# A two-layer fp32 network behind linear attention on one NeuronCore: the dense stage's input halves prepared a block ahead, outputs two slices behind across blocks, gate logits from a split gate matrix

## Chip, core and metric

One NeuronCore of a Trainium2 chip runs the whole program in one launch. The metric is device microseconds per execution, lower is better; a figure for a kernel is the median of several executions.

## What is computed

The reference has three stages, all in fp32. The middle one, called the dense stage here, is where the change lies.

```python
def _attn_ref(q, k, v, w_phi):            # batch 8, heads 8, seq 576, head_dim 64, 128 features
    ...                                    # linear attention with exp features, gives x [4608, 512]

def _moe_ref(x, w_in, w_out):             # dense stage: w_in [512, 2048], w_out [2048, 512]
    h = x @ w_in
    g = h * np.cos(h)
    return (g @ w_out).astype(np.float32)

def _moe2_ref(x, modality_id, w_gate, modality_bias, w1, w2):   # 8 experts, w1 [8,512,1024]
    logits = x @ w_gate + modality_bias[modality_id]
    e_idx = np.argmax(logits, axis=1)
    ...                                    # softmax weight of the chosen expert
    for e in range(E):
        h = np.maximum(x[mask] @ w1[e], 0.0)
        out[mask] = gate_w[mask, None] * (h @ w2[e])
```

## The kernel before

**Split matmuls.** TensorE multiplies fp32r operands in one pass. To keep fp32 accuracy, each large operand is split into a high half (the value rounded to fp32r by a copy) and a low half (the value minus the high half), and a product is the sum of three matmuls: high by high, high by low, low by high. Plain fp32 matmuls are used only for transposes and, before the change, for the gate logits.

**Dense stage.** The 4608 rows are 9 blocks of 512 columns (of x transposed); the 2048 hidden features are 16 slices `f` of 128. For a block and a slice there are two pieces of TensorE work: `hidden(i, f)` (12 matmuls, four 128-row chunks of x by three products, into one of three `ps_h` banks) and `outputs(i, f)` (12 matmuls, four row tiles by three products, accumulated over all 16 slices in four `ps_y` banks). Between them each slice passes a chain of elementwise work on two engines:

- ScalarE: `turns` = h scaled and rounded (L809, from `ps_h`);
- VectorE: subtract the rounding constant (L944), `angle` = h minus turns times 2 pi in two steps (L949, L952), absolute value (L957);
- ScalarE: sine (L817), which gives the cosine of h;
- VectorE: `g` = h times cosine (L963);
- ScalarE: `g_hi`, the high half (L799);
- VectorE: `g_lo`, the low half (L934). `outputs(i, f)` needs it.

All engines run their own instruction stream in program order; semaphores connect them. TensorE issues `outputs(i, f-2)` after `hidden(i, f)`, so a slice's chain has about two slices of time. At a block's end `outputs(i, 14)`, `hidden(i+1, 0)` and `outputs(i, 15)` follow each other.

**Beside the chain**, the same engines carry three other jobs in each block:

- the block's own x (1 MB, one DMA into `place`) is split into `x_hi` (ScalarE L782, two copies of 1024 columns) and `x_lo` (GpSimd L646 one half, VectorE L919 the other) in the last slice of the block before;
- an expert's weights are split, one 128x512 tile per slice: a load into `e_raw`, ScalarE's copy into `e_split[.., 0]` (L823), GpSimd's subtraction into `e_split[.., 1]` (L677), a store;
- the rows of the block before, `x2` (copied out of `ps_y` in slice 0 by ScalarE L792/L793 and VectorE L929/L930), are stored, transposed by TensorE one 128-feature chunk `c` at a time into the bank `ps_t` (L692, `x2_transpose`, slices 2, 4, 6, 8), copied by ScalarE into `x2T` (L775), multiplied by `gate_w` in plain fp32 into the same bank (L697, `logit_product`, slices 3, 5, 7, 9) and added up by VectorE in `logitsT` (L844/L847, `add_logits`, behind `g` of the same slice). At slice 10 the logits are transposed back (L704, `logits_turn`), at slice 11 VectorE picks the expert (`choose`, small instructions L869 to L880) and at slice 12 counts (`count`, L885).

Transposes and products share `ps_t`, so chunk `c+1` is transposed only when chunk `c` has been added (`logit_added`). After the last block the logits of block 8 are made once more in a short tail.

The three lists that place this in the slices, and the wait that ties a transpose to the addition before it:

```python
TRANSPOSE_AT = [2 + 2 * c for c in range(KD)]
PRODUCT_AT = [3 + 2 * c for c in range(KD)]
TURN_AT = 2 * KD + 2
...
wait(pe, logit_added, (KD + 1) * i + c)
```

Of the kernel before, what the change touches and what calls it, by code (L numbers as in the profile page):

```python
# [7 lines left out]
def attention_then_two_moe_layers(  # L8
# [29 lines left out]
    P = 128  # L38
# [37 lines left out]
    with ctx:  # L76
# [424 lines left out]
        with ExitStack() as a:  # L501
# [9 lines left out]
            x_hi = sb("x_hi", [P, KD, BLK], F32R)  # L511
            x_lo = sb("x_lo", [P, KD, BLK], F32R)
            turns = [sb(f"turns{i}", [P, BLK]) for i in range(2)]
            angle = [sb(f"angle{i}", [P, BLK]) for i in range(2)]
            g = [sb(f"g{i}", [P, BLK]) for i in range(2)]
            g_hi = [sb(f"g_hi{i}", [P, BLK], F32R) for i in range(3)]
            g_lo = [sb(f"g_lo{i}", [P, BLK], F32R) for i in range(3)]
            x2 = sb("x2", [P, BT, DM])
            x2T = sb("x2T", [P, DM])
            logitsT = sb("logitsT", [P, BLK])  # L520

            x2_flat = x2[:, :, :].rearrange("p j d -> p (j d)")
# [8 lines left out]
            numbers_i = x2_flat[:, free:free + N_ALL].bitcast(I32)  # L531
            biased = sb("biased", [P, BT, NE])
            top4 = sb("top4", [P, BT])
            e_raw = [sb(f"e_raw{i}", [P, 512]) for i in range(2)]
# [8 lines left out]
            xlo_dve = sem("xlo_dve")  # L543
            h_done = sem("h_done")
# [19 lines left out]
            x2T_copied = sem("x2T_copied")  # L564
# [21 lines left out]
            def blocks(eng, body):  # L586

                body(0, True, True)
                with eng.Fori(1, NBLK - 1) as i:
                    body(i, True, False)  # L590
                body(NBLK - 1, False, False)

            with nc.Block() as block:

                @block.sync
                def _(sp):
# [12 lines left out]
                    def store_x2(i):  # L609

                        sp.wait_ge(x2_act, i + 1)
                        sp.wait_ge(x2_dve, i + 1)
                        sp.dma_start(x2_blocks[i, :, :, :], x2[:, :, :]).then_inc(x2_stored, 16)

                    def body(i, split, first):
                        for f in range(PIECES):
                            if split:

                                wait(sp, elo_done, PIECES * i + f - 1)
                                src = w1_v[i, f // 2, f % 2, :, :] if f < W1P else w2_v[i, f - W1P, :, :]  # L620
                                sp.dma_start(e_raw[f % 2][:, :], src).then_inc(raw_in[f % 2], 16)
                            if f >= 2 and split:
                                store(i, f - 2)
                            elif f < 2 and not first:
                                store(i - 1, PIECES - 2 + f)
# [832 lines left out]
```

## Time and profile before

| | us |
|---|---|
| median of 3 executions | 1872.11 (1869.73 to 1874.26) |
| profiled execution, own time | 1869.81 |
| profiled execution, span of instructions | 1868.2 |
| first matmul of the dense stage, from the span's start | 448.55 |
| last matmul of the dense stage ends about | 1317.1 |

| engine | busy us | share of span |
|---|---|---|
| TensorE matmul (PE) | 1768.0 | 95% |
| VectorE (DVE) | 1138.9 | 61% |
| ScalarE (ACT) | 757.9 | 41% |
| GpSimd (POOL) | 393.2 | 21% |

The span is the time from the first to the last instruction; the execution's own time is 1.6 us longer. Matmuls are pipelined, so a matmul is shown with about 0.39 us though the next one starts 0.227 us after it: the pace is read from starts. A bracket behind a row gives the idle time of that engine before it and the instruction whose semaphore ended it.

### The profile page before, as it was taken

The page shows a single profiled execution, that of the slowest core. Times are in us where ns is not written, and L with a number is a line of the kernel's source. Part 1 is how long each engine was busy: PE and PEld are TensorE (multiplying, and loading weights), DVE is VectorE, ACT ScalarE, POOL GpSimd, SP SyncE. Part 2 cuts the span into 40 slices and gives each one's busy share as a digit, 9 for nine tenths or more (in the row PEclk, how much of TensorE's full clock was granted, in tenths as well). Part 3 has the DMA queues.
Part 4 walks back from the last instruction along what each step waited for, and adds up shares of the span by engine and source line. Part 5 has one row for each costly group of instructions (what it writes and reads, how often), then busy time and mean ns, then how long its engine had stood idle before and what let it go on. Part 6 is the DMA issues. An engine that isn't in the chain of part 4 may idle for free. (4 is left out here: it accounts for less than half of the span.)

```text
span 1868.2 us, 30416 instructions
## 1 busy us (share of the span) xinstructions
PE 1768.0 (95%) x9360; PEld 1421.7 (76%) x9361; DVE 1138.9 (61%) x1792; ACT 757.9 (41%) x1689; POOL 393.2 (21%) x516
## 2 busy tenths in 40 slices
PE   8999999996999999999999999999589999999997
PEld 7888888884777777777777777777468888888885
DVE  6888888885777777777777777676632222222222
ACT  6666766663444444444444444443111111111111
POOL 2222222221222222222222222200111221222121
PEclk9999999998999999999999999999889999999999
DMA  4434344432444343535353444410565115111510
GB/s 151 155 117 154 123 147 133 137 109 74 165 156 160 135 163 123 191 118 180 130 184 118 175 138 155 143 46 1 203 228 209 45 39 214 45 45 39 215 46 28
DMA packets 75924, 239.96 MB, mean 128 GB/s; under 512 B 9390, under 2 KB 9518, under 8 KB 70768
## 3 DMA queue, kind: packets, MB, share of 16 engines
q1 hardware_dynamic: 66928, 209.87, 32.2%
q0 software_dynamic: 8960, 29.63, 4.5%
q8 instruction: 20, 0.33, 0.1%
q14 instruction: 16, 0.13, 0.0%
HBM read 144.04 MB, written 96.21 MB: 129 GB/s over the span
## 5 line engine op out<-in xcount | busy, mean ns | idle before, releaser
L718 PE MATMUL ps_h<-x_hi,w_in_split 128*128 128x512 f32 x1152 | 389.5, 399 | 15.8 <-POOL x_lo L646 11.3
L732 PE MATMUL ps_y<-w_out_split,g_hi 128*128 128x512 f32 x1152 | 357.3, 391 | 11.7 <-DVE g_lo L934 11.7
L718 PEld LDWEIGHTS ps_h<-x_hi,w_in_split 128*128 128x128 f32 x1152 | 217.2, 189 | 93.8 <-issue 27.8
L677 POOL TENSOR_TENSOR e_split<-e_raw,e_split 128x512 fp32r<-128x512 f32 x128 | 165.5, 1293 | 578.2 <-ACT e_split L823 578.2
L732 PEld LDWEIGHTS ps_y<-w_out_split,g_hi 128*128 128x128 f32 x1152 | 214.6, 188 | 63.9 <-DVE g_lo L934 19.8
L817 ACT ACTIVATE angle<-angle,half_pi 128x512 f32<-128x512 f32 x144 | 104.3, 724 | 375.2 <-DVE angle L957 375.2
L718 PE MATMUL ps_h<-x_lo,w_in_split 128*128 128x512 f32 x576 | 225.6, 392 | 0.0
L732 PE MATMUL ps_y<-w_out_split,g_lo 128*128 128x512 f32 x576 | 224.5, 390 | 0.0
L1239 PE MATMUL ps_out<-w_sb,t_hi 128*128 x624 | 199.4, 400 | 1.8 <-DVE t_lo L1406 1.8
L1226 PE MATMUL ps_hid<-w_sb,r_hi 128*128 x624 | 175.6, 403 | 2.6 <-DVE r_lo L1386 1.7
L934 DVE TENSOR_TENSOR g_lo<-g,g_hi 128x512 fp32r<-128x512 f32 x144 | 130.6, 907 | 74.5 <-ACT g_hi L799 70.1
L963 DVE TENSOR_TENSOR g<-ps_h,angle 128x512 f32<-128x512 f32 x144 | 99.5, 691 | 104.9 <-ACT angle L817 104.9
L481 DVE RECIPROCAL rden<-rden 128x288 f32<-128x288 f32 x64 | 125.0, 1953 | 61.9 <-ACT rden L423 61.9
L338 PE MATMUL ps_kv<-vv,kp 128*128 128x128 f32 x1280 | 153.4, 275 | 0.0
L338 PEld LDWEIGHTS ps_kv<-vv,kp 128*128 128x128 f32 x1280 | 148.1, 192 | 0.0
L1226 PEld LDWEIGHTS ps_hid<-w_sb,r_hi 128*128 128x128 f32 x624 | 115.2, 190 | 28.6 <-issue 3.3
L1239 PEld LDWEIGHTS ps_out<-w_sb,t_hi 128*128 128x128 f32 x624 | 114.3, 188 | 26.9 <-issue 2.0
L1401 DVE TENSOR_SCALAR place<-ps_out,gates 128x512 f32<-128x512 f32 x39 | 29.3, 751 | 171.4 <-PE ps_out L1239 171.4
L1394 DVE TENSOR_SCALAR place<-ps_hid 128x512 f32<-128x512 f32 x39 | 27.0, 692 | 169.3 <-PE ps_hid L1226 169.3
L409 ACT ACTIVATE kp<-ps_k,place 128x128 f32<-128x128 f32 x288 | 109.3, 379 | 49.6 <-DVE place L455 24.7
L732 PEld LDWEIGHTS ps_y<-w_out_split,g_lo 128*128 128x128 f32 x576 | 108.1, 188 | 22.9
L1279 ACT ACTIVATE t_hi<-ps_t 128x512 fp32r<-128x512 f32 x78 | 42.4, 595 | 202.1 <-PE ps_t L1250 202.1
(167 smaller groups left out, 2928.3 us busy)
## 6 DMA issues: line engine op xcount, KB each, us to landing
expert_weights_split<-e_split SPq DMA_DIRECT2D x128, 512.0 KB, 3.8
w_sb<-expert_weights_split SPq DMA_DIRECT2D x40, 1024.0 KB, 5.9
e_raw<-in_moe_w SPq DMA_DIRECT2D x128, 256.0 KB, 3.0
vv<-in_v_pad SPq DMA_DIRECT2D x32, 640.0 KB, 3.9
place<-in_qk_t SPq DMA_DIRECT2D x16, 576.0 KB, 6.5
qk<-in_qk_t SPq DMA_DIRECT2D x16, 576.0 KB, 6.6
x_transposed<-room POOLq DMA_DIRECT2D x32, 288.0 KB, 6.1
place<-x_transposed SPq DMA_DIRECT2D x9, 1024.0 KB, 7.5
```

Of the source, the lines that this page charges most:

```text
L338: ins = nc.tensor.matmul(ps_kv[:, at:at + P], kp[mpar][:, (SPLIT - 1) * h + x, s, :], vv[mpar][:, SPLIT * h + x, :], start=(x == 0), stop= ...
L409: nc.scalar.activation(kp[p][:, at, 0, :], src, ACT.Exp, bias=k_neg[p][:, at:at + 1])
L481: nc.vector.reciprocal(rden[c][:, :], rden[c][:, :]).then_inc(rden_done, 1)
L677: nc.gpsimd.tensor_tensor(e_split[f % 2][:, 1, :], e_raw[f % 2][:, :], e_split[f % 2][:, 0, :].bitcast(F32), ALU.subtract).then_inc(elo_do ...
L718: ins = nc.tensor.matmul(ps_h[bank(f)][:, :], w, x[:, c, :], start=(c == 0 and w is hi and x is x_hi), stop=(c == KD - 1 and w is lo))
L732: ins = nc.tensor.matmul(ps_y[j][:, :], x, wout_s[:, f, s, :], start=(f == 0 and n == 0), stop=(f == FT - 1 and n == 2))
L817: nc.scalar.activation(angle[f % 2][:, :], angle[f % 2][:, :], ACT.Sin, bias=half_pi[:, 0:1], scale=-1.0).then_inc(cos_done, 1)
L934: nc.vector.tensor_tensor(g_lo[f % 3][:, :], g[f % 2][:, :], g_hi[f % 3][:, :].bitcast(F32), ALU.subtract).then_inc(glo_done, 1)
L963: nc.vector.tensor_tensor(g[b][:, :], ps_h[bank(f)][:, :], angle[b][:, :], ALU.mult).then_inc(g_done, 1)
L1226: ins = nc.tensor.matmul(ps_hid[h][:, :], x[:, c, :], w(2 * c + h, s), start=(c == 0 and n == 0), stop=(c == KD - 1 and n == 2))
L1239: ins = nc.tensor.matmul(ps_out[:, :], x[:, c, :], w_down(W1P + c, s), start=(c == 0 and n == 0), stop=(c == KF - 1 and n == 2))
L1279: nc.scalar.activation(t_hi[:, 4 * b:4 * b + 4, :].rearrange("p c r -> p (c r)"), ps_t2[b][:, :], ACT.Copy).then_inc(thi_done, 1)
```

## The change

The dense stage alone is changed.

- `x_hi` and `x_lo` exist twice. The next block's x is loaded at slice 2 straight into the free `x_lo` buffer and split in place, one chunk in each of the slices 5, 7, 9, 11: high half by ScalarE, low half by GpSimd (VectorE no longer takes part, except for block 0). A block's first `hidden` waits only for these.
- `outputs` of slices 14 and 15 move into slices 0 and 1 of the next block, so the distance of two slices holds across blocks. Rows are copied out of `ps_y` in slice 1.
- Space: `g` is written over `angle`, `g_hi`/`g_lo` have two buffers instead of three, `e_raw` is gone (the expert tile is loaded into `e_split[.., 1]` and subtracted in place; the next load waits for the store of that buffer), `x2` takes the place of the loaded x.
- Logits: the gate matrix is split once by GpSimd into `gate_s` (8 columns high, 8 columns low, 112 zero columns); a transposed chunk becomes `xt_hi` (ScalarE) and `xt_lo` (VectorE, new function `x2T_low`); the product is two fp32r matmuls, and `choose` adds the two groups of 8 with one more instruction. Transposes move to slices 3, 5, 7, 9, products to 4, 6, 8, 10, the turn to 11, `choose` to 12, `count` to 13. In VectorE's stream `x2T_low` stands at the product's slice and `add_logits` one slice later, both between the absolute value and `g`.

```diff
-            SET_UP_STEPS = 7
-            XP = 2
-            ROUTE_STEPS = 5 + BT
-            TRANSPOSE_AT = [2 + 2 * c for c in range(KD)]
-            PRODUCT_AT = [3 + 2 * c for c in range(KD)]
-            TURN_AT = 2 * KD + 2
+            SET_UP_STEPS = 6
+            ROUTE_STEPS = 6 + BT
+            SPLIT_AT = [5 + 2 * c for c in range(KD)]
+            POOL_FIRST = KD // 2
+            TRANSPOSE_AT = [3 + 2 * c for c in range(KD)]
+            PRODUCT_AT = [4 + 2 * c for c in range(KD)]
+            TURN_AT = 3 + 2 * KD
...
 # SyncE, in a slice f
-                                wait(sp, elo_done, PIECES * i + f - 1)
+                                wait(sp, e_stored[f % 2], 16 * (PIECES // 2 * i + f // 2))
-                                sp.dma_start(e_raw[f % 2][:, :], src).then_inc(raw_in[f % 2], 16)
+                                sp.dma_start(e_split[f % 2][:, 1, :].bitcast(F32), src).then_inc(raw_in[f % 2], 16)
+                            if f == 2 and split:
+                                load_x(i + 1, 1 - b)
+                            if f == 4 and not first:
                                 store_x2(i - 1)
...
 # GpSimd, in a slice f
-                            if f == PIECES - 1:
-                                split_rows(e + 1)
+                            if f in SPLIT_AT:
+                                split_rows(e + 1, 1 - b, SPLIT_AT.index(f))
...
 # TensorE
-                    def logit_product(i, c, rows=x2T, bank=ps_t, alone=True):
-                        pe.wait_ge(x2T_copied, KD * i + c + 1)
-                        nc.tensor.matmul(bank[0:NE, :], gate_w[:, c, :], rows[:, :],
-                                         start=(alone or c == 0), stop=(alone or c == KD - 1)).then_inc(logit_done, 1)
+                    def logit_product(i, c, rows=(xt_hi, xt_lo), bank=ps_t, alone=True):
+                        pe.wait_ge(xt_lo_done, KD * i + c + 1)
+                        for n, x in enumerate(rows):
+                            ins = nc.tensor.matmul(bank[:, :], gate_s[:, c, :], x[:, :],
+                                                   start=(n == 0 and (alone or c == 0)),
+                                                   stop=(n == 1 and (alone or c == KD - 1)))
+                        ins.then_inc(logit_done, 1)
...
-                    def body(i, split, first):
-                        if first:
-                            hidden(i, 0)
-                        for f in range(1, FT):
-                            hidden(i, f)
+                    def body(i, b, split, first):
+                        for f in range(FT):
+                            hidden(i, b, f, first)
                             if f >= 2:
                                 outputs(i, f - 2)
+                            elif not first:
+                                outputs(i - 1, FT - 2 + f)
...
-                        outputs(i, FT - 2)
-                        if split:
-                            hidden(i + 1, 0)
-                        outputs(i, FT - 1)
+                        if not split:
+                            outputs(i, FT - 2)
+                            outputs(i, FT - 1)
...
 # ScalarE, in a slice f, between turns and the sine
-                            if f == 0 and not first:
+                            if f == 1 and not first:
                                 copy_x2(i - 1)
-                            if f == FT - 1 and split:
-                                split_rows(i + 1)
+                            if not first and f in PRODUCT_AT:
+                                copy_x2T(i, PRODUCT_AT.index(f))
+                            if split and f in SPLIT_AT:
+                                split_rows(i + 1, 1 - b, SPLIT_AT.index(f))
...
 # VectorE
+                    def x2T_low(i, c, rows=(xt_hi, xt_lo), bank=ps_t):
+                        dve.wait_ge(xt_hi_done, KD * i + c + 1)
+                        nc.vector.tensor_tensor(rows[1][:, :], bank[:, :], rows[0][:, :].bitcast(F32),
+                                                ALU.subtract).then_inc(xt_lo_done, 1)
...
                             nc.vector.tensor_scalar(bits, bits, 0x7FFFFFFF, None, ALU.bitwise_and).then_inc(angle_done, 1)
-                            if f == 0 and not first:
-                                copy_x2(i - 1)
-                            if f == FT - 1 and split:
-                                split_rows(i + 1)
+                            if not first:
+                                if f == 1:
+                                    copy_x2(i - 1)
+                                if f in PRODUCT_AT:
+                                    x2T_low(i, PRODUCT_AT.index(f))
+                                if f - 1 in PRODUCT_AT:
+                                    add_logits(i, PRODUCT_AT.index(f - 1))
                             dve.wait_ge(cos_done, t + 1)
                             nc.vector.tensor_tensor(g[b][:, :], ps_h[bank(f)][:, :], angle[b][:, :], ALU.mult).then_inc(g_done, 1)
...
-                                if f in PRODUCT_AT:
-                                    add_logits(i, PRODUCT_AT.index(f))
```

The order of instructions at two places. First VectorE, in a block from 1 on, around the first logit product. Before, slices 3 and 4: chunk 0's logits are taken over (L844) behind `g` of slice 3.

```order
L957 TENSOR_SCALAR angle1<-angle1 128x512 [waits rest_done]
L963 TENSOR_TENSOR g1<-ps_h0,angle1 128x512 [waits cos_done]
L841 REGISTER_ALU
L844 COPY logitsT<-ps_t 8x512 [waits logit_done]
L934 TENSOR_TENSOR g_lo0<-g1,g_hi0 128x512 [waits ghi_done]
```

Now, slices 4 and 5: `xt_lo` (L879) and the taking over (L886) stand in front of `g`, behind the absolute value (L999) of slice 4 and of slice 5.

```order
L987 TENSOR_SCALAR turns0<-turns0 128x512 [waits scaled]
L991 SCALAR_TENSOR_TENSOR angle0<-turns0,ps_h1 128x512 [waits glo_done,turns_done]
L994 SCALAR_TENSOR_TENSOR angle0<-turns0,angle0 128x512 [waits part_done]
L999 TENSOR_SCALAR angle0<-angle0 128x512 [waits rest_done]
L878 REGISTER_ALU
L879 TENSOR_TENSOR xt_lo<-ps_t,xt_hi 128x512 [waits xt_hi_done]
L1008 TENSOR_TENSOR angle0<-ps_h1,angle0 128x512 [waits cos_done]
...
L999 TENSOR_SCALAR angle1<-angle1 128x512 [waits rest_done]
L886 COPY logitsT<-ps_t 128x512 [waits logit_done]
L1008 TENSOR_TENSOR angle1<-ps_h2,angle1 128x512 [waits cos_done]
```

The taking over thus moved from behind `g` to in front of it, and one slice later; the new `xt_lo` stands in the same slice as the product that reads it.

Second TensorE, at the end of slice 4 in the same block: the product now waits for `xt_lo_done` and stands in front of slice 5's `hidden`; before, at the end of slice 3, it waited for ScalarE's copy alone.

```order
L732 MATMUL ps_y3<-w_out_split,g_lo1 128x512
L696 ISA
L697 MATMUL ps_t<-x2T,gate_w 8x512 [waits x2T_copied]
L718 MATMUL ps_h1<-x_hi,w_in_split 128x512 [waits g_done]
```

```order
L764 MATMUL ps_y3<-w_out_split,g_lo0 128x512
L722 REGISTER_ALU [waits gate_lo]
L724 MATMUL ps_t<-xt_hi,gate_s 128x512 [waits xt_lo_done]
L724 MATMUL ps_t<-xt_lo,gate_s 128x512
L751 MATMUL ps_h2<-x_hi1,w_in_split 128x512 [waits g_done]
```

The first fence is before, the second is now: the place in the slice is the same, the engine waited for is another, and one fp32 matmul has become two of fp32r.

## Rows read from the trace of the kernel before

**Rows 1.** TensorE's timeline, first matmul of `hidden` slice 0, blocks 3 and 4.

```profile
734.08 0.50 PE L718 MATMUL ps_h<-x_hi,w_in_split 128*128 128x512 f32 x1
...
830.80 0.49 PE L718 MATMUL ps_h<-x_hi,w_in_split 128*128 128x512 f32 x1
```

**Rows 2.** Windows over one block: us, then busy us (count) by engine, clock, DMA.

```profile
638.00:735.00 97.00, 95.50 (x415) 74.03 (x414) 70.62 (x115) 43.06 (x72) 23.09 (x17) 1.00 0.44 151
```

**Rows 3.** TensorE's timeline: slice starts in block 0; slices 8 and 9, block 3.

```profile
462.45 0.39 PE L718 MATMUL ps_h<-x_hi,w_in_split 128*128 128x512 f32 x1
...
467.89 0.39 PE L718 MATMUL ps_h<-x_hi,w_in_split 128*128 128x512 f32 x1
...
781.37 0.50 PE L718 MATMUL ps_h<-x_hi,w_in_split 128*128 128x512 f32 x1
...
784.23 0.62 PE L732 MATMUL ps_y<-w_out_split,g_hi 128*128 128x512 f32 x2
...
786.96 0.60 PE L692 MATMUL ps_t<-ident,x 128*128 128x128 f32 x4
787.31 0.48 PE L718 MATMUL ps_h<-x_hi,w_in_split 128*128 128x512 f32 x1
...
793.91 0.50 PE L718 MATMUL ps_h<-x_hi,w_in_split 128*128 128x512 f32 x1
```

**Rows 4.** ScalarE's and VectorE's timeline in that slice 8, where the chain waits for TensorE.

```profile
784.43 0.60 ACT L809 ACTIVATE turns<-ps_h 128x512 f32<-128x512 f32 x1 [1.51 <-PE ps_h L718]
...
785.06 0.43 DVE L944 TENSOR_SCALAR turns<-turns 128x512 f32<-128x512 f32 x1 [1.08 <-ACT turns L809]
...
786.24 0.69 DVE L952 SCALAR_TENSOR_TENSOR angle<-turns,angle 128x512 f32<-128x512 f32 x1
786.97 0.43 DVE L957 TENSOR_SCALAR angle<-angle 128x512 int32<-128x512 int32 x1
788.18 0.69 DVE L963 TENSOR_TENSOR g<-ps_h,angle 128x512 f32<-128x512 f32 x1 [0.79 <-ACT angle L817]
```

**Rows 5.** Groups by tile: VectorE's PSUM minus SBUF into fp32r, last stage.

```profile
L1406 DVE TENSOR_TENSOR t_lo<-ps_t,t_hi x78: 678/686/692, 1372.9 to 1850.1; 128x512 fp32r<-128x512 f32 x78
```

**Rows 6.** TensorE's timeline: a restart behind a wait.

```profile
731.23 0.73 PE L732 MATMUL ps_y<-w_out_split,g_hi 128*128 128x512 f32 x2 [0.60 <-DVE g_lo L934]
```

**Rows 7.** VectorE's and GpSimd's timeline in slice 15 of block 3.

```profile
828.98 2.31 DVE L952 SCALAR_TENSOR_TENSOR angle<-turns,angle 128x512 f32<-128x512 f32 x1
...
828.33 2.41 POOL L646 TENSOR_TENSOR x_lo<-place,x_hi 128x1024 fp32r<-128x1024 f32 x1 [1.00 <-ACT x_hi L782]
```

**Rows 8.** VectorE's timeline: `g` of slices 11 to 14, block 3.

```profile
806.65 0.69 DVE L963 TENSOR_TENSOR g<-ps_h,angle 128x512 f32<-128x512 f32 x1 [0.79 <-ACT angle L817]
...
813.12 0.69 DVE L963 TENSOR_TENSOR g<-ps_h,angle 128x512 f32<-128x512 f32 x1 [0.79 <-ACT angle L817]
...
820.02 0.69 DVE L963 TENSOR_TENSOR g<-ps_h,angle 128x512 f32<-128x512 f32 x1 [0.79 <-ACT angle L817]
...
825.47 0.69 DVE L963 TENSOR_TENSOR g<-ps_h,angle 128x512 f32<-128x512 f32 x1 [0.79 <-ACT angle L817]
```

**Rows 9.** Timeline of the dense stage's start: ScalarE and TensorE.

```profile
445.01 2.00 ACT L782 ACTIVATE x_hi<-place 128x1024 fp32r<-128x1024 f32 x2 [7.33 <-PEq L206]
...
448.55 0.79 PE L718 MATMUL ps_h<-x_hi,w_in_split 128*128 128x512 f32 x1 [11.30 <-POOL x_lo L646]
```

**Rows 10.** The page's DMA issues: count, KB each, median us to landing.

```profile
expert_weights_split<-e_split SPq DMA_DIRECT2D x128, 512.0 KB, 3.8
...
e_raw<-in_moe_w SPq DMA_DIRECT2D x128, 256.0 KB, 3.0
```

**Rows 11.** TensorE's timeline at the stage's start, and a window over the tail.

```profile
449.14 0.63 PE L718 MATMUL ps_h<-x_lo,w_in_split 128*128 128x512 f32 x1
449.57 1.05 PE L718 MATMUL ps_h<-x_hi,w_in_split 128*128 128x512 f32 x2
...
1317.00:1329.00 12.00, 6.79 (x29) 2.54 (x28) 3.77 (x13) 3.36 (x6) 0.00 (x0) 1.00 0.24 89
```

More of the change, by code:

```diff
@@ L530, in attention_then_two_moe_layers @@
             free += RT * NE
-            numbers_i = x2_flat[:, free:free + N_ALL].bitcast(I32)
+            numbers_i = turns[1][:, 0:N_ALL].bitcast(I32)
             biased = sb("biased", [P, BT, NE])
             top4 = sb("top4", [P, BT])
-            e_raw = [sb(f"e_raw{i}", [P, 512]) for i in range(2)]
             e_split = [sb(f"e_split{i}", [P, 2, 512], F32R) for i in range(2)]
@@ L820, in body @@
                                 act.wait_ge(raw_in[f % 2], 16 * (PIECES // 2 * i + f // 2 + 1))
[L822 to L829 removed]
+                                nc.scalar.activation(e_split[f % 2][:, 0, :], e_split[f % 2][:, 1, :].bitcast(F32),
+                                                     ACT.Copy).then_inc(ehi_done, 1)
+                        if not split:
+                            g_high(i, FT - 1)
+                    act.sem_inc(xt_hi_done, KD)
+                    act.wait_ge(x_in, 16)
+                    for c in range(KD):
+                        split_first(c)
                     blocks(act, body)
@@ L942, in body @@
                                 g_low(i, f - 1)
+                            elif not first:
+                                g_low(i - 1, FT - 1)
                             dve.wait_ge(scaled, t + 1)
@@ L972, in body @@
                                     count(i)
-                        g_low(i, FT - 1)
+                        if not split:
+                            g_low(i, FT - 1)
+                    dve.sem_inc(xt_lo_done, KD)
                     dve.sem_inc(logit_added, KD + 1)
                     dve.sem_inc(routed4, ROUTE_STEPS)
-                    split_rows(0)
+                    for c in range(0, KD, 2):
+                        split_first(c)
                     blocks(dve, body)
                     copy_x2(NBLK - 1)
+                    for c in range(KD):
+                        if c >= 2:
+                            dve.wait_ge(logit_done, KD * NBLK + c - 1)
+                        x2T_low(NBLK, c, ((xt_hi, xt_lo), (g_hi[0], g_lo[0]))[c % 2], (ps_t, ps_h[0])[c % 2])
                     dve.wait_ge(logit_done, KD * (NBLK + 1))
                     dve.sem_inc(logit_added, KD - 1)
-                    cp(logitsT[0:NE, :], ps_h[1][0:NE, :]).then_inc(logit_added, 1)
+                    cp(logitsT[:, :], ps_h[1][:, :]).then_inc(logit_added, 1)
                     choose(NBLK, ps_h[2])
```

206 lines of the change are left out of this document (112 added, 94 removed).

## The prediction

> **What bounds the kernel now.** I read three views in this order: the windows over one block, TensorE's timeline by slices, then the timelines of ScalarE and VectorE over the same slices. The windows say that in a block TensorE is busy for 95.50 of 97 us at full clock, VectorE for 70.62, ScalarE for 43.06 [rows 2]: this stage is TensorE's, and little idle time is left to win. A block takes 96.72 us, from one first matmul to the next [rows 1].
>
> The slices say what the 96.7 us consist of. A plain slice, 24 matmuls, takes 5.44 us, so 0.227 us a matmul; a slice whose end holds four transposes takes 5.94, one whose end holds a plain fp32 logit product 6.60 [rows 3]. Sixteen slices are 87.0, four transposes 4 x 0.50 = 2.0, the turn of the logits, also four transposes, 0.5, four products 4 x 1.16 = 4.6: 94.2 us. The other 2.5 us are stalls at the block's border, where `outputs` of slices 14 and 15 wait for `g_lo` and the first `hidden` for `x_lo`.
>
> The chain of elementwise work is the second bound. Where nothing holds it up, it takes 5.45 us a slice (`g` to `g`, the last two of [rows 8]), no faster than TensorE's 5.44. What delays it is therefore made good only in slices where TensorE has more than 24 matmuls to do. And where TensorE is the slower one, the chain waits for it: in slice 8, `outputs` began at 784.23 and `turns` at 784.43, and the absolute value (L957) began at 786.97 and ended at 787.40 [rows 3, 4]. TensorE had finished that `outputs` and gone on to the next work at 786.96. This half microsecond is what the prediction rests on.
>
> **The change part by part.** *Border.* The 2.5 us of stalls go: x is split long before, and `outputs` of slices 14 and 15 come two slices behind. TensorE's matmuls are only moved.
>
> *Product.* Two fp32r matmuls, 2 x 0.227 = 0.45 us, in place of 1.16: four times 0.7 us less. Work of a block on TensorE is then 87.0 + 2.0 + 0.5 + 1.8 = 91.3 us. Were this all, the block would win 5.4 us.
>
> *Wait for `xt_lo`.* But the product at the end of slice f needs `xt_lo`, and VectorE makes it in the same slice f, behind the absolute value of slice f. That work starts only when `hidden(f)` is complete. By the slice above, the absolute value ends at 787.40. The subtraction is of a form that the last stage has, PSUM minus SBUF to fp32r, 128x512, at 0.69 us [rows 5]: 788.09, and some 0.05 to wake TensorE. TensorE is ready at 786.96, so it stands still for 1.19 us, with `hidden(f+1)` and everything else queued behind the product. A restart costs about 0.11 more (the first pair after a wait takes 0.73 us against 0.62 [rows 3, 6]). That is 1.30 us, four times a block: 5.2. Bounds: 0 if VectorE comes early enough, which the order of its stream excludes as long as `turns` waits for `hidden`; 1.4 if `xt_lo` is slowed.
>
> *Wait for the addition.* `add_logits` goes to the same place one slice later, in front of `g`; the transpose of the next chunk, at the end of that slice, waits for it, since both use `ps_t`; for the last chunk the turn waits. It is a 128x512 instruction too and I take the same 0.69, so again 1.30 us. In the four slices 5, 7, 9, 11 something is added: GpSimd splits a chunk of x there. [Rows 7] show what such a subtraction does to L952, which reads two SBUF tiles: GpSimd ran from 828.33 to 830.74, L952 began at 828.98 and ended at 831.29, 0.55 us after GpSimd. Half that work, 1.2 us, would begin when ScalarE has done `turns` and a copy, in the slice above near 785.6, and end near 786.8; L952 begins at 786.24 [rows 4], would end at 787.35 instead of 786.93, and delay the absolute value by 0.4 to 0.45. So 1.75 us, four times: 7.0. Bounds: 0.45 less each if GpSimd misses L952, up to 0.3 more if it is later.
>
> *Lateness carried to slice 4.* `choose` and `count` lengthen the chain: `g` of slice 11 to `g` of slice 12 takes 6.47, the next 6.90, against 5.45 [rows 8], 2.5 us in all, and now 0.2 more for the added instruction. The copies of `x2` (two of 0.69) stand where VectorE has 0.78 us free before `g` [rows 4]: 0.6 more. Slices 14 to 2 give nothing back, slice 3 gives 0.5. So the chain comes to slice 4 late by 2.5 + 0.2 + 0.6 - 0.5 = 2.8. The distance of two slices, 10.9 us, hides that from `outputs`. The first product has no such slack: it waits for `xt_lo` of its own slice, and all the lateness appears there. I take 2.5; bounds 0 and 3.3.
>
> *What hides.* ScalarE's added copies (four for `xt_hi`, four of x) fall into its wait before the sine (785.03 to 787.40 in [rows 4]). The expert tile's load now waits for a store: some 2.2 us from ScalarE's copy to the store (an estimate: 0.6 for the copy, 1.2 for GpSimd's part, 0.4 between), 3.8 for the store to land, 3.0 for the load [rows 10], 9.0 in all, under the 10.9 of two slices; the two 1 MB transfers at slices 2 and 4 could push one load past that, by up to 1 us a block, which would join the lateness. SyncE's queue has nothing else behind them. GpSimd is at 23 us a block and has room.
>
> **Sum.** A block from 1 to 7: 91.3 + 5.2 + 7.0 + 2.5 = 106.0 against 96.7, 9.3 more, times 7: 65. Block 8 splits neither experts nor x: 91.3 + 8 x 1.30 + about half the lateness, 1.2, against 94.2 (no border behind it): 8.7 more. Block 0 loses the stall at its end, 2.0 less. At the start the first matmul came 3.5 us after ScalarE's first copy [rows 9]; by quarters it needs 0.5 for a copy, 0.7 for VectorE and the wake-up, 2.2 less. The tail's chain gains a subtraction and loses slower products, 0. In all 65 + 8.7 - 2.0 - 2.2 = 69.5 on the profiled execution's 1869.8, or 1939.3. The median of the runs stands 2.3 above that execution: **1942 us**.
>
> **Rivals.** *Half of it (1911 us).* The waits come, but GpSimd misses L952 and the lateness is absorbed before slice 4: 4.3 us less in each of 7 blocks and 1.2 in the last, 31 less. For it: lateness of 2.8 assumes that nothing between slices 14 and 3 gives way. Against: a chain of 5.45 us against a slice of 5.44.
>
> *The waits do not arise (1827 us).* If VectorE reached `xt_lo` and the addition 1.2 us earlier in the slice, before `outputs(f-2)` ends, TensorE would never see them: 5.4 us less in each of 7 blocks, 2.9 in block 8, 2.0 and 2.2 at block 0, 45 less on 1872. It decides at one point: whether the absolute value plus one instruction ends within 2.73 us of the start of `outputs`. [Rows 3, 4] put it at 3.86. For it speaks that TensorE's share of 95.50 in 97 leaves the products as pure savings, and that before the change the same bank was handed back and forth with hardly a wait, since a product read a copy made the slice before.
>
> *The clock falls (above 1956 us).* TensorE would idle eight times a block. At the lower of its two levels a matmul takes 0.43 us, as at the stage's start (449.14 to 449.57), against 0.227 at 2.4 GHz; a fifth of a block's 384 matmuls at that level would be 77 x 0.2 = 16 us more per block, some 2065 us. Against: over the tail the clock was 1.00 with TensorE busy for 6.79 of 12 us [rows 11]. The Trainium skill (TensorE: Matmul & The Clock Gate, "A second HAM failure mode: psum-queue depth-cycling") says that frequent short idling between groups of matmuls can make the clock swing between its levels; by that rule this case would be the likely one, but the window over the tail does not bear it out.
>
> *In between (1868 to 1905 us)*: only the products or only the transposes wait.
>
> **How the numbers follow.** Chances: the forecast with its bounds (1920 to 1956) 0.70; half of it 0.13; in between 0.06; no waits 0.08; clock 0.03. A range of 1905 to 1956 takes the first two, 0.83; its upper end has 14 us for loads that come late and for slower restarts. A measurement here tells about 0.2% from no change. Slower by more: 0.70 + 0.13 + 0.03 + 0.04 = 0.90; within it 0.02; faster 0.08.
>
> **What would show it.** Right: idle time of TensorE before the product, ended by `xt_lo`, and before transposes and turn, ended by the addition, over 1 us each, 32 of either kind; the longest at slice 4; slices of about 7.2 and 7.7 us from 4 to 11 and of 5.44 elsewhere; L952 stretched in slices 5, 7, 9, 11; TensorE's busy time lower by some 20 us. Wrong: a block near 91 us, or `xt_lo` ending before `outputs` does.

## The result, and the profile after

The changed kernel takes **1950.88 us** (median of 4 executions, 1949.41 to 1951.38) against 1871.62 for the kernel before on the same chip: ratio 1.0421, 95% interval 1.0403 to 1.0439. The forecast was 1942, its range ended at 1956. In the profiled execution the dense stage runs from 448.82 to 1396.9, 948.1 us; before it was 868.6. The 79.5 us are nearly the whole difference of the spans, 1949.6 against 1868.2.

The page of the changed kernel, TensorE first, shows almost the same busy time as before, over a longer span:

```profile
PE 1767.7 (91%) x9360; PEld 1441.5 (74%) x9361; DVE 1159.0 (59%) x1829; ACT 764.0 (39%) x1707; POOL 417.3 (21%) x544
```

TensorE's timeline gives the block period, first matmul of `hidden` slice 0 in blocks 4 and 5; it answers to [rows 1]:

```profile
862.26 0.39 PE L751 MATMUL ps_h<-x_hi,w_in_split 128*128 128x512 f32 x1
...
968.81 0.39 PE L751 MATMUL ps_h<-x_hi,w_in_split 128*128 128x512 f32 x1
```

That is 106.55 us, against 96.72. The periods of blocks 1 to 7 are 108.5, 106.8, 108.8, 106.55, 108.7, 106.5, 105.3: those of blocks 1, 3 and 5 are about 2 longer than the ones behind them. The list of waits says what TensorE stands for (line, releaser, us in total, times, longest). Before the change it had none of these:

```profile
PE ps_t L724 <- DVE xt_lo L879: 46.3, 32, 3.3
PE ps_t L718 <- DVE logitsT L889: 22.4, 16, 1.5
...
PE ps_t L733 <- DVE logitsT L889: 11.2, 8, 1.5
PE ps_t L718 <- DVE logitsT L886: 11.1, 8, 1.5
```

64 waits, 32 of each kind, 91 us: 46.3 before products, 44.7 before transposes and the turn. Where they stand is seen in TensorE's timeline from slice 4 to slice 8 of block 3 (L751 begins a slice, L724 is the product, L718 the transposes):

```profile
777.46 0.48 PE L751 MATMUL ps_h<-x_hi,w_in_split 128*128 128x512 f32 x1
...
786.52 0.50 PE L724 MATMUL ps_t<-xt_hi,gate_s 128*128 128x512 f32 x1 [3.33 <-DVE xt_lo L879]
...
787.09 0.57 PE L751 MATMUL ps_h<-x_hi,w_in_split 128*128 128x512 f32 x1
...
795.78 0.66 PE L718 MATMUL ps_t<-ident,place 128*128 128x128 f32 x4 [1.45 <-DVE logitsT L886]
...
796.19 0.48 PE L751 MATMUL ps_h<-x_hi,w_in_split 128*128 128x512 f32 x1
...
802.85 0.50 PE L724 MATMUL ps_t<-xt_hi,gate_s 128*128 128x512 f32 x1 [0.94 <-DVE xt_lo L879]
...
803.42 0.40 PE L751 MATMUL ps_h<-x_hi,w_in_split 128*128 128x512 f32 x1
...
810.92 0.48 PE L751 MATMUL ps_h<-x_hi,w_in_split 128*128 128x512 f32 x1
```

Slices 4 to 7 take 9.63, 9.11, 7.22 and 7.50 us. Slice 6 is as forecast, slice 7 takes 0.2 less. Slice 4 has the long wait. Slice 5 is 1.6 longer than slice 7, though its wait is no longer: its `hidden` takes 4.3 us (787.09 to 791.43, where `outputs` begins) in place of 2.7. The windows show why (us, then busy us (count) by engine, granted clock, DMA; the first window answers to [rows 2]):

```profile
638.00:735.00 97.00, 85.24 (x370) 67.99 (x370) 65.36 (x100) 40.56 (x70) 24.57 (x19) 0.98 0.38 141
...
789.00:792.00 3.00, 3.00 (x11) 2.35 (x11) 0.05 (x1) 0.37 (x1) 0.00 (x0) 0.74 0.48 192
795.00:803.00 8.00, 6.28 (x29) 4.97 (x30) 5.28 (x10) 3.73 (x7) 1.29 (x1) 1.00 0.26 99
```

After TensorE stood still for 3.33 us its clock was granted at 0.74 over 789 to 792: the lower of its two levels (1.2 and 2.4 GHz) for part of it. Over 795 to 803, with waits of 1.45 and 0.94, it was 1.00.

GpSimd's and VectorE's timelines show the subtraction in slice 5 that stretches VectorE's second angle step (L994; L952 before), as [rows 7] did, and behind it the addition for which the transposes wait:

```profile
792.82 1.30 POOL L659 TENSOR_TENSOR x_lo<-x_lo,x_hi 128x512 fp32r<-128x512 f32 x1 [4.32 <-ACT x_hi L812]
...
793.44 1.23 DVE L994 SCALAR_TENSOR_TENSOR angle<-turns,angle 128x512 f32<-128x512 f32 x1
...
795.04 0.68 DVE L886 COPY logitsT<-ps_t 128x512 f32<-128x512 f32 x1
```

In blocks 3 and 5 the excess of 2.2 us shows on VectorE, at `g_lo` of slice 15. It is the first instruction behind the loop's jump back (the loop's body is now two blocks long: 1 and 2, 3 and 4, 5 and 6):

```profile
761.05 0.69 DVE L975 TENSOR_TENSOR g_lo<-angle,g_hi 128x512 fp32r<-128x512 f32 x1 [2.94 <-issue]
```

`g_lo` begins after 2.94 us (2.79 at block 5) for which the trace names no releaser; elsewhere it is 0.70, and that ended by `g_hi`. Block 1 has no jump before it. Its excess stands in slices 2, 4 and 5 (6.03, 10.02 and 9.65, against 5.44, 9.81 and 8.53 in block 4), in slice 5 because the clock was low for longer there.

### The profile page after: what moved, and what is told of

It is laid out like the page before. It is cut to its first block and busy times, and to the rows that moved or that the text cites. A ratio compares the mean times of both kernels' runs of the same rounds, so it can differ in the third digit from the quotient of the medians.

```text
span 1949.6 us, 30170 instructions
## 1 busy us (share of the span) xinstructions
PE 1767.7 (91%) x9360; PEld 1441.5 (74%) x9361; DVE 1159.0 (59%) x1829; ACT 764.0 (39%) x1707; POOL 417.3 (21%) x544
## 5 line engine op out<-in xcount | busy, mean ns | idle before, releaser
L751 PE MATMUL ps_h<-x_hi,w_in_split 128*128 128x512 f32 x1152 | 390.7, 401 | 9.8 <-DVE x_lo L961 9.2
L701 POOL TENSOR_TENSOR e_split<-e_split 128x512 fp32r<-128x512 f32 x128 | 165.6, 1294 | 544.9 <-ACT e_split L858 544.9
L751 PEld LDWEIGHTS ps_h<-x_hi,w_in_split 128*128 128x128 f32 x1152 | 221.8, 193 | 58.3 <-DVE x_lo L961 9.6
L751 PE MATMUL ps_h<-x_lo,w_in_split 128*128 128x512 f32 x576 | 228.8, 397 | 0.0
L975 DVE TENSOR_TENSOR g_lo<-angle,g_hi 128x512 fp32r<-128x512 f32 x144 | 133.6, 928 | 93.8 <-ACT g_hi L830 87.4
L844 ACT ACTIVATE turns<-ps_h 128x512 f32<-128x512 f32 x144 | 84.9, 590 | 144.5 <-PE ps_h L751 144.4
L1008 DVE TENSOR_TENSOR angle<-ps_h,angle 128x512 f32<-128x512 f32 x144 | 99.5, 691 | 69.3 <-ACT angle L854 69.3
L987 DVE TENSOR_SCALAR turns<-turns 128x512 f32<-128x512 f32 x144 | 60.6, 421 | 117.3 <-ACT turns L844 117.3
L751 PEld LDWEIGHTS ps_h<-x_lo,w_in_split 128*128 128x128 f32 x576 | 111.1, 193 | 22.7
```

What stands on the lines that cost most here:

```text
L701: nc.gpsimd.tensor_tensor(e_split[f % 2][:, 1, :], e_split[f % 2][:, 1, :].bitcast(F32), e_split[f % 2][:, 0, :].bitcast(F32), ALU.subtrac ...
L751: ins = nc.tensor.matmul(ps_h[bank(f)][:, :], w, x[:, c, :], start=(c == 0 and w is hi and x is x_hi[b]), stop=(c == KD - 1 and w is lo))
L844: nc.scalar.activation(turns[f % 2][:, :], ps_h[bank(f)][:, :], ACT.Copy, bias=ROUND, scale=1 / (2 * math.pi)).then_inc(scaled, 1)
L975: nc.vector.tensor_tensor(g_lo[f % 2][:, :], g[f % 2][:, :], g_hi[f % 2][:, :].bitcast(F32), ALU.subtract).then_inc(glo_done, 1)
L1008: nc.vector.tensor_tensor(g[b][:, :], ps_h[bank(f)][:, :], angle[b][:, :], ALU.mult).then_inc(g_done, 1)
```

## The experiments

All kernels below compute everything. The first four ask whether the waits stand by themselves; the medians of the kernel before, on the same chip, are 1872.25 for these.

**All three kinds half a slice later.** TensorE issues product, transposes and turn between `hidden(f+1)` and `outputs(f-1)`:

```diff
                             hidden(i, b, f, first)
+                            if not first:
...
+                                if f - 1 in PRODUCT_AT:
+                                    logit_product(i, PRODUCT_AT.index(f - 1))
+                                if f - 1 in TRANSPOSE_AT:
+                                    x2_transpose(i, TRANSPOSE_AT.index(f - 1))
+                                if f == TURN_AT + 1:
+                                    logits_turn(i)
                             if f >= 2:
                                 outputs(i, f - 2)
...
-                                if f in PRODUCT_AT:
-                                    logit_product(i, PRODUCT_AT.index(f))
...
```

> Edit: TensorE's body issues the logit product, the transposes and the turn not behind outputs(f-2) of slice f but half a slice later, between hidden(f+1) and outputs(f-1); nothing else changes. Theory A (TensorE waits only because these matmuls are queued too early, 2.7 us before their operands are made): the 91 us of waits on xt_lo and on the addition go, TensorE's clock keeps its upper level in slice 5 and gives back another 8 x 1.5 = 12 us, so about 1951 - 103 = 1848 us, block period 92 to 95. Rival B (the elementwise chain with its added instructions is itself longer than a slice, and TensorE's waits only show it): slices 4 to 11 keep 7.2 to 7.7 us, block period 104 or more, 1935 us or more.

Measured: **1835.07 us**, ratio to before 0.9805 (0.9789 to 0.9822). The waits on the addition are gone from the list, those on `xt_lo` in the blocks are 1.9 us in all. Block periods are 91.5 to 93.7. The chain was never too slow; its results were asked for half a slice too early. Theory B falls. The gain, 116 us, is 13 more than theory A's 103, which took the idle time of the list as the cost: by the slices 4 to 11 of blocks 1 to 8, less their work, the waits cost 109 us and the clock 9.

**Only the products later.**

> Edit: only the four logit products go half a slice later; transposes and turn stay behind outputs. Theory A (each wait stands by itself): the waits on xt_lo (46 us in all, 32 of them) go, those on the addition stay (45 us), the clock drop behind the 3.3 us wait goes: 1951 - 46 - 12 = 1893 us. Rival B (what makes slice 4's wait 3.3 us long is lateness of the chain, which has to be paid once a block at the first place where TensorE waits in the same slice): the transposes of slice 5 now wait 3 us or more, the clock falls behind them instead, and only 32 x 1.2 = 38 us go: 1913 us.

Measured: **1889.71 us**, 1.0088 (1.0070 to 1.0107), with executions from 1885.94 to 1893.84. Its list of waits of TensorE:

```profile
PE ps_t L718 <- DVE logitsT L887: 15.9, 8, 2.2
PE ps_t L718 <- DVE logitsT L890: 15.1, 16, 1.0
```

Its timeline of TensorE, slice 5 of block 3:

```profile
775.00 0.66 PE L718 MATMUL ps_t<-ident,place 128*128 128x128 f32 x4 [2.17 <-DVE logitsT L887]
```

And its window behind that wait, the granted clock third from the end:

```profile
775.00:778.00 3.00, 3.00 (x11) 2.50 (x12) 1.70 (x2) 1.25 (x3) 1.28 (x1) 0.66 0.30 97
```

The time is nearer to A, but B is seen too: the slice-5 wait has grown to 2.2 us, and the clock falls behind it (0.66), now in slice 6, where the starts of `hidden` spread over 3.9 to 4.2 us instead of 2.5 in blocks 1 to 7. What makes up for it is something neither theory had counted: the product now stands ahead of `outputs` in the slices of the transposes, so TensorE comes to those 0.45 later, and the later waits for the addition are 1.0 instead of 1.5. Lateness and clock drop follow the long wait, whichever instruction it stands before.

**Only transposes and turn later.**

> Edit: only the transposes and the turn go half a slice later; the products stay behind outputs. Theory A (each wait stands by itself): the waits on the addition (22.4 + 11.1 + 11.2 = 45 us) go, slice 4's 3.3 us wait and the clock drop behind it stay: 1906 us. Rival B (TensorE's waits for the addition were what let the chain catch up): the products of slices 6, 8 and 10 now wait longer than 1.2 us, by the 0.5 to 0.7 us that the addition puts into the chain, 1918 to 1925 us.

Measured: **1899.24 us**, 1.0150 (1.0133 to 1.0167), as A said, some 7 us better. The products wait as long as ever, not longer as B said, and nothing waits on the addition:

```profile
PE ps_t L724 <- DVE xt_lo L880: 46.1, 32, 3.4
```

**GpSimd's subtraction earlier.**

```diff
+                            if split and f in SPLIT_AT:
+                                split_rows(i + 1, 1 - b, SPLIT_AT.index(f))
                             act.wait_ge(h_done, t + 1)
...
-                            if split and f in SPLIT_AT:
-                                split_rows(i + 1, 1 - b, SPLIT_AT.index(f))
```

> Edit: ScalarE copies the chunk of x (x_hi) ahead of its wait for hidden(f) instead of behind turns(f), so that GpSimd's subtraction in slices 5, 7, 9 and 11 runs some 3 us earlier; nothing else moves. Theory A (GpSimd's subtraction stretches VectorE's second angle step, and TensorE's wait for the addition carries all of that): the step falls from about 1.2 to 0.69 us in those slices, the waits on the addition get 0.4 us shorter, 28 x 0.4 = 11 us: 1940 us. Rival B (the stretch is absorbed): the step is short but the time stays within 3 us of 1951.

Measured: **1937.82 us**, 13.1 below the changed kernel's 1950.88. In its list the waits on the addition are 30.0 us instead of 44.7:

```profile
PE ps_t L718 <- DVE logitsT L889: 15.0, 16, 0.9
...
PE ps_t L733 <- DVE logitsT L889: 7.5, 8, 0.9
PE ps_t L718 <- DVE logitsT L886: 7.5, 8, 0.9
```

In the timelines of GpSimd and VectorE, the two no longer meet in slice 5:

```profile
785.31 1.58 POOL L659 TENSOR_TENSOR x_lo<-x_lo,x_hi 128x512 fp32r<-128x512 f32 x1
...
790.13 0.69 DVE L994 SCALAR_TENSOR_TENSOR angle<-turns,angle 128x512 f32<-128x512 f32 x1
```

14.7 us over 28 places is 0.53 us each. Theory A holds.

**The change without its split gate** (before: 1871.90). The product is again one fp32 matmul, a slice behind its transposes, and the addition stands behind `g` again:

```diff
-                        pe.wait_ge(xt_lo_done, KD * i + c + 1)
-                        for n, x in enumerate(rows):
-                            ins = nc.tensor.matmul(bank[:, :], gate_s[:, c, :], x[:, :],
...
+                        pe.wait_ge(xt_hi_done, KD * i + c + 1)
+                        nc.tensor.matmul(bank[0:NE, :], gate_w[:, c, :], rows[0][:, :],
```

> Edit: the change without its split gate. x double-buffered and split a block ahead and every slice's outputs two slices behind stay; the logit product is again one plain fp32 matmul of x2T, issued a slice behind its transposes, added behind g. Theory A (the border part of the change is worth what the stalls at the border cost, and only the split gate loses): a block is 16 x 5.44 + 4 x 0.50 + 0.5 + 4 x 1.16 = 94.2 against 96.7, 7 x 2.5 + 2 (block 0) = 20 us less than before, 1852 us. Rival B (what the border no longer waits for is late elsewhere, as the lateness of the elementwise chain and the copies of the layer's output): 96 to 97 us a block, 1865 to 1875 us.

Measured: **1853.63 us**, 0.9900 (0.9884 to 0.9917), as A said. Blocks 4, 6 and 7 take 94.2 (block 4 by its first matmul and the next block's), blocks 3 and 5, behind the jump, 96.0 and 95.6:

```profile
820.56 0.39 PE L748 MATMUL ps_h<-x_hi,w_in_split 128*128 128x512 f32 x1
...
914.77 0.39 PE L748 MATMUL ps_h<-x_hi,w_in_split 128*128 128x512 f32 x1
```

So the border part is worth 18 us by itself. The 79 us that the whole change loses are the split gate's: as it is placed, it costs 97.

**The loop written out**, in the changed kernel and in the kernel with all three half a slice later:

```diff
-                with eng.Fori(0, (NBLK - 3) // 2) as n:
+                for n in range((NBLK - 3) // 2):
```

> Edit: the changed kernel with its loop over pairs of blocks written out; the order on every engine is the same. Theory A (VectorE's 2.9 us of idle time in slice 15, for which nothing in the trace is named, is the jump back of the loop, and it makes blocks 1, 3 and 5 take 108.7 in place of 106.5): all blocks 106.5 or less, 3 x 2.2 = 6.5 us less, 1944 us. Rival B (it is the fetching of instructions, which a longer program does too): idle stretches of that kind in every block, 1951 us or more.

> Edit: products, transposes and turn half a slice later, and the loop over pairs of blocks written out. Theory A (the jump back costs blocks 1, 3 and 5 what they take above 91.55 there: 92.8, 93.65, 93.24): 5 us less than with the loop, 1830 us. Rival B (fetching in a longer program): 1835 us or more.

Measured: **1941.91 us** (9.0 less) and **1828.07 us** (7.0 less than 1835.07; ratio to before 0.9768, 0.9752 to 0.9785). In the first of the two, VectorE's timeline shows `g_lo` of slice 15 without the idle time, and `count` (L928) as one row of four additions:

```profile
753.65 1.02 DVE L975 TENSOR_TENSOR g_lo<-angle,g_hi 128x512 fp32r<-128x512 f32 x1 [0.70 <-ACT g_hi L830]
...
846.99 1.87 DVE L928 TENSOR_TENSOR room<-room 128x8 f32<-128x8 f32 x4
```

In the changed kernel, with its loop, the same `count` is (VectorE's timeline, block 3):

```profile
854.25 1.28 DVE L928 TENSOR_TENSOR room<-room  x1
855.78 0.17 DVE L928 TENSOR_TENSOR room<-room  x1 [0.25 <-DVE room L928]
...
856.62 0.17 DVE L928 TENSOR_TENSOR room<-room  x1 [0.25 <-DVE room L928]
```

Both theories A hold for blocks 3 and 5: 105.8 in place of 108.8 and 108.7, in the better kernel 91.3 in place of 93.65 and 93.24. For block 1 they do not: it still takes 107.4 and 92.7 (108.5 and 92.8 with the loop), so its excess is not the jump's. And more comes than the jump: `count` takes 1.87 us instead of 2.54 (854.25 to 856.79), since in the loop some 0.25 us pass before each of its last three additions.

The kernel before jumps back too, once a block, with one block in its body. There the first instruction behind the jump, `turns` of slice 0, has 0.31 us of idle time before it, ended by ScalarE (VectorE's timeline):

```profile
738.54 0.43 DVE L944 TENSOR_SCALAR turns<-turns 128x512 f32<-128x512 f32 x1 [0.31 <-ACT turns L809]
```

So the 2.9 us are new with the loop over pairs of blocks; what in that loop takes them, no run here shows. Blocks 2 to 7 take 105.8 with the loop written out. In the better kernel they take 91.27, as its first matmuls of blocks 5 and 6 show:

```profile
902.45 0.39 PE L751 MATMUL ps_h<-x_hi,w_in_split 128*128 128x512 f32 x1
...
993.73 0.39 PE L751 MATMUL ps_h<-x_hi,w_in_split 128*128 128x512 f32 x1
```

That is the 91.3 us of pure work of the prediction: TensorE no longer waits.

**Earlier subtraction where nothing waits.** The edit of the fourth experiment on top of the first:

> Edit: products, transposes and turn half a slice later, and ScalarE copies the chunk of x ahead of its wait for hidden(f). Theory A (with TensorE no longer waiting for the addition, a stretched angle step costs nothing, since slices 4 to 12 now have 0.45 us more of TensorE's work than of the chain's): 1835 us, within 2 us. Rival B (the stretch still adds to the chain, and the 0.3 to 0.9 us that slice 5 takes above 5.9 come from it): 1828 to 1832 us.

Measured: **1853.57 us**, 18.5 above the kernel without it: neither theory. ScalarE, VectorE and GpSimd at slice 5 of block 3:

```profile
762.90 0.62 ACT L812 ACTIVATE x_hi<-x_lo 128x512 fp32r<-128x512 f32 x1
763.42 0.58 ACT L846 ACTIVATE turns<-ps_h 128x512 f32<-128x512 f32 x1
...
764.03 1.45 DVE L987 TENSOR_SCALAR turns<-turns 128x512 f32<-128x512 f32 x1
...
763.59 1.61 POOL L659 TENSOR_TENSOR x_lo<-x_lo,x_hi 128x512 fp32r<-128x512 f32 x1
```

Here `hidden(f)` is complete before ScalarE comes to it, so the copy in front of `turns` no longer fills a wait: `turns` comes 0.5 us later, which `g_lo` on VectorE hides. But GpSimd follows the copy at once and now meets the step L987, which takes 1.45 us. In the first experiment, whose subtraction comes later, it takes 0.41 (VectorE's timeline, slice 5 of block 3):

```profile
755.95 0.41 DVE L987 TENSOR_SCALAR turns<-turns 128x512 f32<-128x512 f32 x1
```

From `g` of slice 4 to `g` of slice 5 the chain takes 6.55 us (761.63 to 768.18) instead of 5.70 (753.62 to 759.32), and such a slice comes four times a block; slices 6, 8, 10 and 12, 0, 1 and 2 take longer. The same edit wins 13 us where the chain waits for TensorE and loses 18 where it does not. The Trainium skill (SBUF — State Buffer, "SBUF: two separate sides") says that the port pair which VectorE and GpSimd share goes for a whole instruction to whichever starts first: a GpSimd instruction, or a VectorE one that runs in a two-port mode or has two SBUF inputs. The rows agree with the whole instruction: GpSimd started first, and L987 ended 0.28 us after it (765.48 against 765.20). That L987, with one SBUF input, runs in a two-port mode, no row shows.

**What makes slice 4's wait long, and the clock fall** (before: 1871.80). VectorE's count is moved to where it stands idle:

```diff
-                                if f == TURN_AT + 2:
+                                if f == TURN_AT + 2 and i == NBLK - 1:
                                     count(i)
...
+                            if f == 5 and i > 1:
+                                count(i - 1)
                             dve.wait_ge(scaled, t + 1)
```

> Edit: the changed kernel with its loop written out (1941.9 us, 105.8 a block), and VectorE's count of block i done in slice 5 of block i + 1, where VectorE stands idle for 3 us, instead of in slice 13 of its own block. Theory A (the 1.8 us by which slice 4 takes longer than slices 6, 8 and 10 is lateness that the chain carries over from count and choose, and hidden(5) is slow only because the wait before it is that long): count lengthens the chain by 6.90 - 5.45 = 1.45 us, so slice 4 falls from 9.0 to about 7.6, hidden(5) from 3.6 back to 2.5, in the six blocks 2 to 7: 6 x 2.5 = 15 us less, 1927 us. Rival B (slice 4 waits long for a reason of its own, as the copies of the layer's output or the border): slice 4 stays near 9 us, 1938 us or more. Rival C (lateness goes, but the clock falls whatever the wait's length): 6 x 1.45 = 9 us less, 1933 us.

Measured: **1926.43 us**, 15.5 below the loop written out. TensorE's timeline at slice 4 of block 3:

```profile
777.74 0.47 PE L724 MATMUL ps_t<-xt_hi,gate_s 128*128 128x512 f32 x1 [1.50 <-DVE xt_lo L879]
```

The window behind that wait:

```profile
778.00:781.00 3.00, 3.00 (x14) 2.45 (x14) 2.08 (x6) 0.90 (x2) 1.30 (x1) 1.00 0.90 306
```

Slice 4 takes 7.78, slice 5 7.50, in blocks 2 to 7 alike, and the clock is 1.00. In block 1, where there is nothing to count yet and block 0 hands on a late chain of its own, the wait is 3.4 and `hidden(5)` takes 4.7 as in block 1 of the changed kernel. Theory A holds: blocks 2 to 7 take 103.5 in place of 105.8, slice 4's extra wait is for the most part lateness carried from the block before (0.6 of it is left against slice 6's 7.21), and in these blocks the clock falls behind that wait alone.

**VectorE's one-time constants spread over block 0**, on the fastest kernel:

```diff
+                            if first and f >= 4:
+                                next(constants, None)
...
-                            if first and f == 4:
-                                make_constants()
```

> Edit: products, transposes and turn half a slice later, loop written out (1828.1 us), and VectorE's seven one-time constants in block 0, which stand behind g of slice 4 as one run, one a slice from slice 4 on in its 0.79 us of waiting for the sine. Theory A (as one run they hold up g_lo by 3.2 us, which shows in slices 6 and 11 to 14 of block 0 and in slice 5 of block 1; spread, each hides in the wait): 3 to 6 us less, 1823 us. Rival B (what they hold up is given back by block 1 anyway): 1828 us, within 1.5.

Measured: **1827.24 us**, 0.8 below 1828.07, with executions from 1825.72 to 1830.11. Block 0 is 2.0 us shorter in the trace (89.54 to 87.52), block 1's slice 5 is as long as before. The 3 to 6 us of theory A do not come. B's number does, but not its reason: block 1 takes 92.71 in both and gives nothing back. The 2.0 us of block 0 lie within the scatter of the executions.

## Why the prediction was right, and where it was off

The mechanism was the one forecast, with every place. By its own steps, for block 4 of the changed kernel:

| term, us a block | predicted | measured |
|---|---|---|
| TensorE's work | 91.3 | 91.3 (block period without waits) |
| four waits for `xt_lo` | 5.2 | 5.4 (slice 6: 7.24, of it 5.89 work, 1.35 x 4) |
| four waits for the addition | 7.0 | 6.2 (slice 7: 7.50, of it 5.94 work, 1.56 x 4) |
| lateness at slice 4 | 2.5 | 2.6 (9.81 less 7.24) |
| clock behind slice 4's wait | 0 | 1.0 (8.53 less 7.50) |
| sum | 106.0 | 106.5 |

- **Products.** Right: 1.35 against 1.30.
- **Additions.** The stretch by GpSimd was there, in the slices named, at 0.53 instead of 0.45 each; the plain wait was 1.03 (slices of 6.97 in the fourth experiment) instead of 1.30. The step that failed is the sentence that took "again 1.30 us" from the product. Transposes behind a wait lost less than the product did.
- **Lateness.** Right in size and place. Moving `count` took 1.25 us off slice 4, so it is a main part of it, as the step had it. What it did not see: 0.8 of the 2.6 comes from the loop (slice 4 takes 9.02 with the loop written out). Nor is the chain of 5.45 us a slice one that nothing holds up: GpSimd's subtraction of the expert tile stretches `g_lo` in nearly every slice of blocks 1 to 7. In block 8, where no experts are split, `g_lo` takes 0.69, `g` follows `g` after 5.13 us, and slice 4 is late by 0.35 where the step had 1.2 (GpSimd's and VectorE's timelines, blocks 4 and 8):

```profile
866.56 1.29 POOL L701 TENSOR_TENSOR e_split<-e_split 128x512 fp32r<-128x512 f32 x1 [4.16 <-ACT e_split L858]
867.39 1.02 DVE L975 TENSOR_TENSOR g_lo<-angle,g_hi 128x512 fp32r<-128x512 f32 x1 [0.70 <-ACT g_hi L830]
...
1308.26 0.69 DVE L1008 TENSOR_TENSOR angle<-ps_h,angle 128x512 f32<-128x512 f32 x1 [0.79 <-ACT angle L854]
1309.65 0.69 DVE L975 TENSOR_TENSOR g_lo<-angle,g_hi 128x512 fp32r<-128x512 f32 x1 [0.70 <-ACT g_hi L830]
...
1313.39 0.69 DVE L1008 TENSOR_TENSOR angle<-ps_h,angle 128x512 f32<-128x512 f32 x1 [0.79 <-ACT angle L854]
```

- **The clock** is the first term missed. It had been weighed as a rival, at a fifth of a block's matmuls or not at all; the window over the tail, TensorE busy for 6.79 of 12 us [rows 11], was read as evidence that idling does no harm. That window ends just before the clock fell. The same trace has, right behind it, a wait of 2.69 us, and the next 3 us at 0.60 (TensorE's timeline, and a window):

```profile
1329.10 0.36 PE L1185 MATMUL ps_route<-room 128*128 128x8 f32 x2 [2.69 <-PEq L593]
...
1329.00:1332.00 3.00, 0.58 (x4) 0.52 (x4) 2.04 (x11) 1.73 (x2) 0.00 (x0) 0.60 0.65 210
```

In the changed kernel the clock took 0.9 to 2.1 us in six of the blocks 1 to 7, some 9 us, and nothing in block 7, whose wait was 3.32. Of the rule in the Trainium skill (TensorE: Matmul & The Clock Gate, "A second HAM failure mode: psum-queue depth-cycling"), by which frequent short idling makes the clock swing, the changed kernel's trace bears out little: the train of waits of 0.94 to 1.47 us in slices 6 to 11 left it at 1.00, the one wait of 3.33 us did not.
- **The loop** is the second. The prediction took each block to be alike. The kernel before jumps back once a block and VectorE hardly waits there; with two blocks in the body it stands 2.9 us, which costs blocks 3 and 5 some 2.2 us each, of which some 0.5 is a longer clock drop.
- **Blocks 0 and 8.** 2.8 less (predicted 2.0) and 8.2 more (8.7). What follows the stage takes 1.6 more (0).
- **Start.** Predicted 2.2 us less, seen 0.3 more in this execution: the first matmul came 1.4 us after ScalarE's first copy instead of 3.5, as the step had it, but that copy began 2.4 us later than in [rows 9], since the stage before ended later:

```profile
447.41 2.19 ACT L815 ACTIVATE x_hi<-place 128x512 fp32r<-128x512 f32 x4 [7.34 <-PEq L206]
...
448.82 0.80 PE L751 MATMUL ps_h<-x_hi,w_in_split 128*128 128x512 f32 x1 [9.18 <-DVE x_lo L961]
```

In the ten experiments, whose start is the same, the first matmul stands at 446.5 on the mean (445.4 to 448.3). So the start scatters by more than the gain, and the gain rests on the 1.4 us against 3.5; the kernel before has one trace alone.

The whole: blocks 1 to 7 cost 74.2 us more (predicted 65): the clock about 9, the jump about 4 and the products 1 more, the additions 6 less. That the whole came out within 9 us is in part luck, since the additions were priced too high and the clock and the jump at nothing. The sign "TensorE's busy time lower by some 20 us" did not come, 1768.0 to 1767.7, and was a poor one: a matmul that starts behind a wait or at the lower clock is recorded longer (L724 at 0.50 and 0.39 for a pace of 0.227), so busy time is not work. The slices were the right measure. Of the rivals, the one at 1827 us had its price about right: the kernel in which `xt_lo` comes before TensorE asks for it takes 1835.07, and 1828.07 with the loop written out. Its condition, VectorE ready within 2.73 us, was read rightly from [rows 3, 4] as not met.

## What to carry to other kernels

When an operand comes from the same slice's chain, compare the time at which it will be ready, read from the trace of before, with the time at which the consumer's queue reaches it; if it is late by half a slice, move the consumer behind the next piece of independent work, which here turned 79 us lost into 37 won (44 with the loop written out). Price a wait together with what it does to the clock and with the lateness it uncovers. When a loop's body grows, look again at what its jump back costs. Whether a small instruction in front of another is free depends on which engine is late there: the same edit gave 13 us in one order and cost 18 in the other.

## What the runs showed of the hardware

- TensorE's granted clock fell after waits of 2.2 to 3.4 us in 32 of the 35 blocks 1 to 7 of the five kernels that had one such wait a block (the changed kernel, with products later, with transposes later, with x earlier, with its loop written out), and `hidden` took 3.4 to 4.7 us instead of 2.5 between its first and last start; after waits of 0.9 to 1.5 us it was 1.00 in every window read. The fall is not certain: ten of the eleven new kernels have the same wait of 2.5 us in slice 6 of block 0, and over 481 to 487 six show a clock of 0.72 and four 1.00. What decides, no run here shows.
- A loop's jump back held VectorE for 2.94 and 2.79 us with no releaser named, where the body has two blocks, and for some 0.3 us at most where it has one. That it is the loop is shown, since the idle time goes when the loop is written out; what in it takes the time is not.
- Four small dependent additions took 2.54 us with places computed from the loop's number, 1.87 with constant ones.
- A VectorE instruction that ran into GpSimd's subtraction ended after it: those of 0.69 us alone by 0.55 (L994 at 794.67, GpSimd at 794.12) and 0.56 (`g_lo` at 868.41, GpSimd at 867.85), L987, 0.42 alone, by 0.28.
